# Global values of a pair beside the next pair's values, and the search's comparison table with its steps innermost

### What does this kernel compute?

```python
k_all = concatenate([k_g, k_l]); v_all = concatenate([v_g, v_l])      # 32 global + 512 local rows, 64 columns
out_g = softmax(scale * q_g @ k_all.T) @ v_all                        # 32 global queries of each head
out_l = softmax([scale * q_l @ k_g.T, banded(scale * q_l @ k_l.T)]) @ v_all   # |i - j| <= 32
x = rows(out_g, out_l)                       # 4 batches, 8 heads: 2304 tokens x 512
# _moe_ref: all token-expert logits in falling order; a token goes to the first expert
# that has room (cap 288); then relu(x @ w1[e]) @ w2[e]
# _moe2_ref: h = x @ w_in; g = P(h) / Q(h); out = g @ w_out
```

### What was edited?

The global values of a pair are computed in the next pair's turn, one head at a time (32 output rows and 64 columns per head) into pX; the queries are turned behind the global scores; their scaling by VectorE is one instruction instead of two. The global keys and queries are loaded for four heads at a time, with a semaphore of their own, and the edge rows of the values for both heads in one transfer. The values of a pair are loaded in the middle of the pair before it. ScalarE's `weigh` of tile 3 goes ahead of the copy of the queries. The first pair is taken out of the loop. The comparison tables `kval` and `ge` of the search change their layout from [128, 32, 19] to [128, 19, 32].

```diff
-        QKD, VD = 6, 7
+        def first(n):
+            return isinstance(n, int) and n == 0
+
+        QKD, VD = 4, 5
 
         def load_qk(sp, n, par):
-            for dst, src in ((qn, q_l), (kn, k_l)):
+            for dst, src in ((kn, k_l), (qn, q_l)):
                 for h in range(2):
                     row = src[bass.ds(2 * n + h, 1), :, :].rearrange("h s d -> (h s) d")
                     sp.dma_start(dst[par][:, :, h * D:(h + 1) * D], row.rearrange("(i p) d -> p i d", p=P))\
                         .then_inc(s_qk[par], 16)
+
+        def load_global(sp, m):
             for r, src in enumerate((k_g, q_g)):
-                sp.dma_start(kqgn[par][r * SG:(r + 1) * SG, :, :], src[bass.ds(2 * n, 2), :, :].rearrange("h g d -> g h d"))\
-                    .then_inc(s_qk[par], 16)
+                sp.dma_start(kqgn[r * SG:(r + 1) * SG, :, :], src[bass.ds(4 * m, 4), :, :].rearrange("h g d -> g h d"))\
+                    .then_inc(s_kqg, 16)
...
+            whole = v[:, :, :, :].rearrange("p h i d -> p (h i) d")
+            sp.dma_start(whole[SG:SG + WINDOW, 0:2 * NI - 1, :],
+                         rows[P:2 * SL, :].rearrange("(c p) d -> p c d", p=P)[0:WINDOW]).then_inc(s_v[par], 16)
+            sp.dma_start(whole[SG + WINDOW:ED, 1:2 * NI, :],
+                         rows[0:2 * SL - P, :].rearrange("(c p) d -> p c d", p=P)[P - WINDOW:P]).then_inc(s_v[par], 16)
...
+            def send_global(n, par):
                 sp.wait_ge(s_og, n + 2)
                 sp.sem_inc(s_sp, 1)
                 sp.dma_start(x_dram[bass.ds(S * (n // HP), SG), bass.ds(P * (n % HP), P)]
                              .rearrange("g (h d) -> h g d", h=2), og_sb[par][:, :]).then_inc(s_ogst[par], 16)
+
+            def body(n, m, par, last):
                 if last == PAIRS:
-                    load_v(sp, n + 2, par)
+
+                    sp.wait_ge(s_xp, 3 * n + 3)
+                    sp.sem_inc(s_sp, 1)
+                    load_qk(sp, n + 2, par)
+
+                if not first(n):
+                    send_global(n - 1, 1 - par)
+                    if last != PAIRS - 1:
+                        load_v(sp, n + 1, 1 - par)
+
+                sp.wait_ge(s_o, n + 2)
+                sp.sem_inc(s_sp, 1)
+                if last == PAIRS and par == 0:
+                    load_global(sp, m + 1)
+                sp.dma_start(x_dram[bass.ds(S * (n // HP) + SG, SL), bass.ds(P * (n % HP), P)]
+                             .rearrange("(i p) d -> p i d", p=P), o_sb[par][:, :, :]).then_inc(s_xst[par], 16)
 
             both_parities(sp, body)
+            send_global(PAIRS - 1, 1)
...
+                if kind == 1:
+                    pe.wait_ge(s_og, given)
+                if kind == 2:
+                    pe.wait_ge(s_kqg, 32 * loaded)
...
+            def times_values_g(n, par, out):
+                pe.wait_ge(s_ptsb[0], 3 * n + 4)
+                for c in range(NI + 1):
+                    for h in range(2):
+                        rows, cols = slice(h * SG, (h + 1) * SG), slice((2 * c + h) * SG, (2 * c + h + 1) * SG)
+                        if c < NI:
+                            nc.tensor.matmul(out[rows, 0:D], probT_g[:, cols], vn[par][:, h, c, :], start=c == 0, stop=False)
+                        else:
+                            last = nc.tensor.matmul(out[rows, 0:D], probT_g[0:ED, cols], vedge[par][:, h, 0, :],
+                                                    start=False, stop=True)
+                last.then_inc(s_gv, 1)
...
                 scores(n, 2, par)
                 scores(n, 3, par)
-                if more:
-                    turn(1 - par, 1, loaded, 3 * n + 4, n + 1)
+                if not first(n):
+                    if more:
+                        pe.wait_ge(s_xe, 3 * n + 4)
+                    else:
+                        pe.wait_ge(s_o, n + 1)
+                    times_values_g(n - 1, 1 - par, pX)
                 times_values(n, m, 0, par)
                 times_values(n, m, 1, par)
 
@@ -407,6 +444,8 @@
...
                 nc.tensor.matmul(pS[0:2 * SG, 0:SL], qgT[par][:, :, :], kT[par][:, :, 0:P], start=True, stop=True)
                 nc.tensor.matmul(pS[0:2 * SG, SL:SL + SG], qgT[par][:, :, :], kT[par][:, 0, P:P + SG], start=True, stop=True)\
                     .then_inc(s_scores_g, 1)
+                if more:
+                    turn(1 - par, 1, loaded, 3 * n + 4, n + 1)
                 turn_probs(n, 2)
                 turn_probs(n, 3)
                 if more:
...
-                pe.wait_ge(s_ptsb[0], 3 * n + 4)
-                for c in range(NI):
-                    nc.tensor.matmul(pT[1][0:2 * SG, 0:P], probT_g[:, c * 2 * SG:(c + 1) * 2 * SG],
-                                     vn[par][:, :, c, :], start=c == 0, stop=False)
-                nc.tensor.matmul(pT[1][0:2 * SG, 0:P], probT_g[0:ED, NI * 2 * SG:(NI + 1) * 2 * SG],
-                                 vedge[par][:, :, 0, :], start=False, stop=True).then_inc(s_pv, 1)
-
             both_parities(pe, body)
+            times_values_g(PAIRS - 1, 1, pT[1])
 
             pe.wait_ge(s_xg, 16 * B)
...
                 weigh(n, 2, par)
+                weigh(n, 3, par)
                 if more:
                     queries(1 - par, 3 * n + 4)
-                weigh(n, 3, par)
                 probs(n, 3)
...
+            def finish_global(n, m, par, out):
+                dve.wait_ge(s_gv, n + 1)
+                dve.wait_ge(s_rinv, 4 * n + 4)
+                dve.wait_ge(s_ogst[par], 16 * m + 1)
+                nc.vector.tensor_scalar(og_sb[par][:, :], out[0:2 * SG, 0:D], rowinv_g[:, :], None, ALU.mult).then_inc(s_og, 1)
...
-        kval = sb("kval", [P, KG, NT + 1], BF16)
+        kval = sb("kval", [P, NT + 1, KG], BF16)
...
-                nc.vector.tensor_tensor(ge[:, 0:k, t0:t1], y[:, t0:t1].unsqueeze(1).to_broadcast([P, k, t1 - t0]),
-                                        kval[:, 0:k, t0:t1], ALU.is_ge).then_inc(s_ge, 1)
+                nc.vector.tensor_tensor(ge[:, t0:t1, 0:k], y[:, t0:t1].unsqueeze(2).to_broadcast([P, t1 - t0, k]),
+                                        kval[:, t0:t1, 0:k], ALU.is_ge).then_inc(s_ge, 1)
...
-                last = nc.tensor.matmul(pO[0:E, 0:k], choice[:, t, :], ge[:, 0:k, t], start=t == 0, stop=t == NT - 1)
+                last = nc.tensor.matmul(pO[0:E, 0:k], choice[:, t, :], ge[:, t, 0:k], start=t == 0, stop=t == NT - 1)
```

More of the change, by code:

```diff
@@ L85, in routed_ffn @@
         kn = [sb(f"kn{i}", [P, NI, 2 * D]) for i in range(2)]
-        kqgn = [sb(f"kqgn{i}", [P, 2, D]) for i in range(2)]
+        kqgn = sb("kqgn", [P, 4, D])
         vn = [sb(f"vn{i}", [P, 2, NI, D]) for i in range(2)]
@@ L184, in routed_ffn @@
         s_v = [sem(f"s_v{i}") for i in range(2)]
+        s_kqg = sem("s_kqg")
         s_xp = sem("s_xp")
@@ L203, in routed_ffn @@
         s_ot = sem("s_ot")
+        s_gv = sem("s_gv")
         s_lgsum = sem("s_lgsum")
@@ L243, in setup_dve @@
                 nc.vector.memset(kT[i][:, 0, P + SG + WINDOW:KW], 0.0).then_inc(s_zero, 1)
-                nc.vector.memset(kqgn[i][2 * SG:P, :, :], 0.0).then_inc(s_zero, 1)
-                nc.vector.memset(vedge[i][SG:SG + WINDOW, :, NI - 1, :], 0.0).then_inc(s_zero, 1)
-                nc.vector.memset(vedge[i][SG + WINDOW:ED, :, 0, :], 0.0).then_inc(s_zero, 1)
+                nc.vector.memset(vedge[i][SG:SG + WINDOW, 1, NI - 1, :], 0.0).then_inc(s_zero, 1)
+                nc.vector.memset(vedge[i][SG + WINDOW:ED, 0, 0, :], 0.0).then_inc(s_zero, 1)
+            nc.vector.memset(kqgn[2 * SG:P, :, :], 0.0).then_inc(s_zero, 1)
             nc.vector.memset(logit2[:, :, :], 0.0).then_inc(s_zero, 1)
@@ L255, in setup_dve @@
                 dve.sem_inc(s, 1)
-        ZEROS = 18
+        ZEROS = 17
         def both_parities(engine, body):
-            with engine.Fori(0, PAIRS // 2 - 1) as m:
+            for par in range(2):
+                body(par, 0, par, PAIRS)
+            with engine.Fori(1, PAIRS // 2 - 1) as m:
                 for par in range(2):
@@ L285, in load_v @@
                          vl[bass.ds(2 * n, 2), :, :].rearrange("h (i p) d -> p (h i) d", p=P)).then_inc(s_v[par], 16)
-            for h in range(2):
[L287 to L291, removed]
+            rows = vl[bass.ds(2 * n, 2), :, :].rearrange("h s d -> (h s) d")
+            whole = v[:, :, :, :].rearrange("p h i d -> p (h i) d")
[3 more added lines that the diff above has]
+                         rows[0:2 * SL - P, :].rearrange("(c p) d -> p c d", p=P)[P - WINDOW:P]).then_inc(s_v[par], 16)
+            for h in range(2):
                 grow = vg[bass.ds(2 * n + h, 1), :, :].rearrange("h s d -> s h d")
@@ L301, in attention_sp @@
                 load_qk(sp, n, n)
+                if n == 0:
+                    load_global(sp, 0)
                 load_v(sp, n, n)
@@ L308, in attention_sp @@
                         sp.dma_start(wg2[rows, :, h * E:(h + 1) * E], gates[rows, :, :]).then_inc(s_wgate, 16)
+            def send_global(n, par):
```

(18 more changed lines are left out.)

### What did one profiled run look like?

The page is one execution under the profiler, slowest core; times in us unless marked ns, Lnnn a source line. Parts: engine busy times, 40 slices in busy tenths (PEclk is TensorE's granted clock), DMA queues, the critical chain, the costliest instruction groups (busy, mean ns, idle before and its releaser), DMA issues.

```text
span 1040.4 us, 22600 instructions
## 1 busy us (share of the span) xinstructions
PE 914.8 (88%) x7732; PEld 835.9 (80%) x7732; DVE 759.0 (73%) x2163; ACT 496.3 (48%) x1092; POOL 142.8 (14%) x150
## 2 busy tenths in 40 slices
PE   5888988993189999999989999998999999899994
PEld 4666766773188898998889889988989898899994
DVE  4555555663467987798699779878977987897583
ACT  3545555650032762474276337426723752573561
POOL 2243522000100102101010201101020101102001
PEclk9899999995579999999999999999999999999998
DMA  4677896416713103202220320023032002302000
GB/s 99 201 215 230 234 277 163 112 46 240 206 62 97 28 1 102 88 15 57 71 77 0 102 81 22 25 77 102 0 102 81 22 18 85 99 3 83 21 1 22
DMA packets 118828, 92.75 MB, mean 89 GB/s; under 512 B 76816, under 2 KB 101392, under 8 KB 117136
## 3 DMA queue, kind: packets, MB, share of 16 engines
q1 hardware_dynamic: 101568, 58.25, 19.4%
q0 software_dynamic: 17232, 34.14, 10.6%
HBM read 79.20 MB, written 13.11 MB: 89 GB/s over the span
## 4 chain that ended last, share of the span: by engine, by line
PE 58%; DVE 18%; issue 6%; SPq 6%; ACT 6%; DMA 3%; POOL 1%; DVEq 0%; ACTq 0%; POOLq 0%
PE pS L1247 12%; PE pS L1249 10%; PE pS L1248 10%; PE pO L980 6%; PE pT L1247 2%; DVE den L1525 2%; PE pT L1248 2%; PE pT L1249 2%; DMA kqgn<-in_q_g 2%; DVE num L1539 2%; DVE num L1541 2%; SPq L275 2%; DVE g_lo L1518 2%; PE pS L353 2%; ACT habs L1444 1%
## 5 line engine op out<-in xcount | busy, mean ns | idle before, releaser
L1247 PE MATMUL pS<-x_hi,win_hi 128*128 128x272 f32 x512 | 150.0, 293 | 5.4 <-DVE num L1531 4.6
L1249 PE MATMUL pS<-x_hi,win_lo 128*128 128x272 f32 x512 | 148.2, 289 | 0.0
L1248 PE MATMUL pS<-x_lo,win_hi 128*128 128x272 f32 x512 | 147.5, 288 | 0.0
L1247 PEld LDWEIGHTS pS<-x_hi,win_hi 128*128 128x128 f32 x512 | 96.3, 188 | 8.7 <-DVE num L1531 6.3
L1248 PEld LDWEIGHTS pS<-x_lo,win_hi 128*128 128x128 f32 x512 | 96.4, 188 | 0.0
L1249 PEld LDWEIGHTS pS<-x_hi,win_lo 128*128 128x128 f32 x512 | 96.3, 188 | 0.0
L1247 PE MATMUL pT<-g_hi,wout_hi 128*128 128x272 f32 x256 | 76.3, 298 | 22.0 <-DVE g_lo L1518 18.5
L1673 POOL DMA_INDIRECT out<-orow,number x32 | 41.8, 1305 | 372.3 <-DVE orow L1637 365.0
L1247 PE MATMUL pS<-x_hi,w_hi 128*128 128x272 f32 x256 | 82.6, 323 | 3.9 <-DVE orow L1637 3.9
L1390 ACT ACTIVATE h_hi<-pS 128x272 fp32r<-128x272 f32 x64 | 25.5, 398 | 120.2 <-PE pS L1249 120.1
L1648 POOL DMA_INDIRECT xrow<-x_rows,number_next x32 | 39.5, 1234 | 299.1 <-DVE number_next L953 260.5
(11 more groups left out here) (246 smaller groups left out, 2682.2 us busy)
## 6 DMA issues: line engine op xcount, KB each, us to landing
w_raw<-in_moe_w SPq DMA_DIRECT2D x64, 512.0 KB, 4.4
qn<-in_q_l SPq DMA_DIRECT2D x32, 128.0 KB, 2.5
kn<-in_k_l SPq DMA_DIRECT2D x32, 128.0 KB, 2.6
vn<-in_v_l SPq DMA_DIRECT2D x16, 256.0 KB, 2.8
x_rows<-o_sb SPq DMA_DIRECT2D x16, 256.0 KB, 2.3
stage<-in_moe_w_in POOLq DMA_DIRECT2D x4, 1024.0 KB, 5.6
win_hi<-in_moe_w_in POOLq DMA_DIRECT2D x4, 1024.0 KB, 8.0
stage<-in_moe_w_out POOLq DMA_DIRECT2D x4, 1024.0 KB, 8.9
```

The source lines that it names most:

```text
L1247: nc.tensor.matmul(dst, hi, x_hi, start=start, stop=False)
L1248: nc.tensor.matmul(dst, hi, x_lo, start=False, stop=False)
L1249: return nc.tensor.matmul(dst, lo, x_hi, start=False, stop=stop)
```

### How fast was the old version?

| what | value |
|---|---|
| time, median of 3 runs | 1042.77 us (1042.52 to 1043.88) |
| profiled execution: time, span | 1042.13 us, 1040.4 us |
| TensorE busy, VectorE busy | 914.8 us (88%), 759.0 us (73%) |
| 0 to 245 us (attention): TensorE busy, granted clock, DMA share | 199.29 us, 0.94, 0.61 |
| 245 to 275 us (first search): TensorE busy, granted clock | 10.47 us, 0.50 |
| 275 to 1040.4 us: TensorE busy, granted clock | 705.07 us, 0.98 |
| TensorE idle until a transfer of kqgn landed, in attention | 26.7 us in 8 waits |
| counting matmuls (L980) | 952 records, 61.3 us busy |

### Did it help?

The edit saved 4.0% of the run time.

The changed kernel takes 1001.37 us (four runs, 1000.18 to 1001.68), the kernel before 1043.32 us beside it: the ratio is 0.9596, with a 95% interval of 0.958 to 0.9613.

What follows compares the result with a forecast made beforehand. The prediction took TensorE to bound the kernel and summed 1042.8 - 20 (table layout) - 3 (order on TensorE in attention) - 3 (stalls) = 1017 us, range 1007 to 1037.

Steps and rivals of the forecast that it cites:

- the largest term: Search: counting matmuls reading adjacent values, about 30 ns apart instead of 58, 24 us less, counted as 20 us.
- waits on the comparison: Search: some of the counting matmuls' 24 us comes back as TensorE waiting for the comparison; 20 us counted.
- a slower comparison: Search on VectorE: the comparison may cost a little more, its repeated operand standing still along the inner axis; no size.
- The stalls of attention: Attention: three transfers fewer per pair and keys and queries not gated by small global ones shorten 26.7 us, perhaps 3 us.
- its slower case: Whole kernel: the stride costs nothing, later values add 0.5 us to each of 16 pairs, 1051 us; slower 0.05.
- The order on TensorE: Attention: keys' turn waits only for the output tile, 0.6 us gained, most given back; zero to 0.3 us per pair, 3 us.
- the moved values of the global queries: Attention: global values move into the next pair as 10 matmuls of 64 columns, about 1.2 us at some 60 ns each.

### Why was the prediction wrong?

It forecast 1017 us (1007 to 1037), and 1001.37 us was measured. The direction and the largest term were right, the sizes were too small, that of the stalls by a factor of three.

**The main cause of the outcome** is the layout of the search's comparison table. 816 counting matmuls read 32 values 36 bytes apart and stood 59 ns apart; with adjacent values it is 25 to 31 ns. With this layout alone put into the kernel before, the time behind attention fell from 795.9 to 771.7 us and the kernel took 1021.75 us instead of 1042.48. It is the reach of the step: with the values 4 bytes apart the matmuls were as quick as with 2, with 18 bytes as slow as with 36, and with 18 bytes in the otherwise changed kernel the time behind attention was 796.1 us again. Steps between 4 and 18 bytes were not run.

**The size of that term.** The prediction expected a spacing of about 30 ns and 28 ns less for each of 864 matmuls, 24 us, and took 4 us off for waits on the comparison. There are 816 such matmuls (17 in a count, not 18), and their busy time fell by 28.2 us, some 35 ns for each. The waits grew by 3.1 us, and 24.8 us were gained, 5 more than it counted. It argued rightly that 58 ns at both levels of the clock can't be the array's own speed. It also foresaw a slower comparison: 320 values take 491 instead of 325 ns where the repeated operand stands still along the inner axis. VectorE, busy for 77% of the span, had the room for it but for those 3.1 us.

**The stalls of attention**, the step that failed. The prediction gave 3 us to fewer transfers and to keys no longer gated by small ones. The stalls shrank by 9.2 us, and mostly for another reason: the place of the loads in SyncE's queue. Before, the keys and queries of a later pair were issued behind the seven transfers of values, the last one that the keys' turn waits for 11.2 us behind the output's store. With the values merely put behind the keys and queries the kernel before became 12.0 us faster, with every transfer and every wait still there, and its stalls shrank by 9.4 us. With all 15 transfers per pair and the keys' wait for the small ones back in the changed kernel it lost only 3.2 us, less than attention differs between kernels with the same attention. The prediction saw the values' later load as a risk alone, the core of its slower case; it costs 2 to 5 us of waits and frees more than that. It also left out what a stall costs beyond its own length: behind a wait of 3.81 us the granted clock was 0.66 for 4 us, and four turns took 1.11 instead of 0.66 us. The listed waits for transfers fell by only 5.5 us of the 9.2.

**The order on TensorE** was to give 3 us. The mechanism was read rightly: the keys' turn (TensorE turning the next pair's keys) waits for the output tile alone, and part is given back ahead of the global scores. But the moved values of the global queries were priced at 1.2 us, as if each piece kept 60 ns; they take 0.69 us, 35 ns for each of 20 instructions. The two heads go to different 32 columns of the array. The Trainium skill, TensorEngine Tiling (Array Packing), section Key Properties, states that tiles of the array load weights and multiply in parallel; the 35 ns agree with that but don't show it, since no run here had the heads on the same columns and the weights are also only 32 columns wide, where they were 64. A period lost 0.28 us and the last one 1.2 us, 5.1 us in all. No run changed this order alone; the two lengths of an undisturbed period, 12.05 and 11.78 us, stand in four kernels each.

In sum, measured and (forecast): the table's layout 24.8 us (20), the stalls 9.2 us (3), the order on TensorE 5.1 us (3), and 1.9 us at attention's two ends (none): 41.0 us, the difference of the spans. What shortened the two ends was not looked for.

### What carries over to other kernels?

Look at the byte step of what a small matmul streams, not at its column count alone: if a group of 32-column matmuls stands 59 ns apart and the 4-column ones 26 ns at the same step, lay the table out so that the streamed axis is the inner one, even if the engine that writes it becomes slower and has room. Compare spacings from starts at two levels of the clock: one that stays the same isn't set by the array's pace. It may still be a floor of another kind (the 4-column matmuls stood 26 ns apart at 0.50 and 27 ns at 1.00), so vary the step to learn whether the read is what costs.

In a queue that one engine fills in order, measure the time from the event that allows a load to its issue, and put what the next stage needs first ahead of what it needs later. A term for "fewer transfers" is not a term for their order, and each wants its own run.

### What did the runs show of the hardware that was not expected?

- A matmul of 32 bf16 columns and 8 columns of weights: 25 ns from start to start with a step of 2 bytes at clock 1.00; 59 ns with 36 bytes, at clock 0.50 and at 1.00 alike, and the same record (239 ns) with 18 bytes. With 4 bytes the record is that of 2 bytes (178 ns).
- The comparison on VectorE: 325 ns for 320 bf16 values with ten adjacent ones in every operand (321 ns for 288 with nine), 491 ns for 320 with 32 adjacent ones but one operand repeated along them, 458 ns with two adjacent ones at a time.
- After a stall of 3.81 us, four instructions that turn keys (128 x 128) took 1.11 us instead of 0.66 us, and the granted clock was 0.66 in the 4 us behind it: a stall cost more than its own length. TensorE's granted clock over attention was 0.94 before and 0.96 after.
- With the DMA engines busy at a share of 1.0, the issue of one small transfer (kqgn) held SyncE for 2.27 us and that of the next one for 0.38 us; in the changed kernel two transfers of queries took 4.69 us to issue. What decides between them was not looked for.
- Attention, with the same instructions, took 223.7 to 228.3 us in three kernels that differ only behind it, and 244.5 and 248.6 us in two others, the kernel before and the one with the layout alone.
